# Attention ahead of two MLPs: another order of loads, of weight splitting and of the score products

**Profile.** One profiled execution on the slowest core, in us unless ns is written; L12 is line 12 of the kernel. 1 busy time (PEld: TensorE's weight loads), 2 busy tenths in 40 slices (PEclk: granted clock), 3 DMA queues, 4 the chain that ended last, 5 costly groups with the idle time before them and its releaser, 6 DMA issues.

```text
span 927.0 us, 15609 instructions
## 1 busy us (share of the span) xinstructions
PE 908.0 (98%) x5280; PEld 839.9 (91%) x5280; DVE 526.8 (57%) x1241; ACT 378.0 (41%) x886; POOL 195.0 (21%) x287
## 2 busy tenths in 40 slices
PE   6999899999999999999999999999999999999998
PEld 4666699999999999999999989998989999999997
DVE  7778744233233233233254688677677777676765
ACT  6888622223232222232222335444444444444433
POOL 6888886000000000000049940000000000000000
PEclk9999999999999999999999999999999999999999
DMA  6555440000000000000034300100100100100101
GB/s 200 151 175 175 145 137 1 1 0 0 0 0 0 0 0 0 0 0 0 1 115 135 114 2 1 34 0 0 34 0 0 34 0 0 34 0 0 35 1 35
DMA packets 25700, 36.12 MB, mean 39 GB/s; under 512 B 4672, under 2 KB 13376, under 8 KB 25664
## 3 DMA queue, kind: packets, MB, share of 16 engines
q1 hardware_dynamic: 25088, 35.14, 11.8%
q10 hardware_dynamic: 576, 0.52, 0.2%
HBM read 30.93 MB, written 4.72 MB: 38 GB/s over the span
## 4 chain that ended last, share of the span: by engine, by line
PE 91%; DMA 3%; DVE 2%; POOL 2%; issue 1%; SPq 0%; ACT 0%; DVEq 0%; ACTq 0%
PE psum L410 42%; PE psum L444 22%; PE psum L429 20%; DMA k_raw<-k_t 3%; PE psum L329 3%; PE psum L395 2%; POOL probs L291 1%; PE psum L363 1%; PE psum L366 1%; DMA win_raw<-w_in 0%; DVE g_lo L679 0%; DVE work L717 0%; POOL win_lo L297 0%; DVE probs L639 0%; PE psum L369 0%
## 5 line engine op out<-in xcount | busy, mean ns | idle before, releaser
L410 PE MATMUL psum<-xs,win_hi 128*128 (+1 forms) x1536 | 391.3, 335 | 0.0
L410 PEld LDWEIGHTS psum<-xs,win_hi 128*128 128x128 f32 x1536 | 279.6, 188 | 8.2
L410 PE MATMUL psum<-xs,win_lo 128*128 (+1 forms) x768 | 257.8, 336 | 0.0
L516 ACT ACTIVATE g_hi<-work 128x384 fp32r<-128x384 f32 x192 | 101.0, 526 | 220.8 <-DVE work L696 154.0
L686 DVE SCALAR_TENSOR_TENSOR work<-psum,work 128x384 f32<-128x384 f32 x96 | 53.5, 557 | 172.0 <-ACT work L521 171.8
L679 DVE TENSOR_TENSOR g_lo<-work,g_hi 128x384 fp32r<-128x384 f32 x192 | 117.5, 612 | 57.4 <-ACT g_hi L516 57.4
L410 PEld LDWEIGHTS psum<-xs,win_lo 128*128 128x128 f32 x768 | 144.1, 188 | 0.0
L444 PE MATMUL psum<-g_hi,wout_hi 128*128 128x384 f32 x384 | 128.3, 334 | 0.0
L444 PE MATMUL psum<-g_lo,wout_hi 128*128 128x384 f32 x384 | 128.3, 334 | 0.0
L444 PE MATMUL psum<-g_hi,wout_lo 128*128 128x384 f32 x384 | 128.3, 334 | 0.0
L521 ACT ACTIVATE work<-psum 128x384 f32<-128x384 f32 x96 | 47.2, 491 | 192.1 <-PE psum L410 192.1
(11 more groups left out here) (58 smaller groups left out, 976.7 us busy)
## 6 DMA issues: line engine op xcount, KB each, us to landing
win_raw<-w_in SPq DMA_DIRECT2D x32, 256.0 KB, 3.0
wout_raw<-w_out SPq DMA_DIRECT2D x32, 256.0 KB, 3.2
q_raw<-q_t SPq DMA_DIRECT2D x16, 288.0 KB, 3.7
k_raw<-k_t SPq DMA_DIRECT2D x16, 288.0 KB, 4.3
v_raw<-v_main SPq DMA_DIRECT2D x16, 256.0 KB, 3.0
out<-x SPq DMA_DIRECT2D x10, 192.0 KB, 1.9
out<-x SPq DMA_DIRECT2D x12, 128.0 KB, 1.7
out<-x SPq DMA_DIRECT2D x10, 64.0 KB, 1.6
```

Source lines behind the costliest of these rows:

```text
L410: last = pe.matmul(o, wi[:, f, w], xs[:, bass.ds(par, 1), part, k, :], start=(k == 0 and n == 0), stop=(k == DT - 1 and n == 2))
L516: act.activation(g_hi[:, f % HID_RING, :], work2[:, f % 2, :], ACT.Copy).then_inc(g_hi_ready, 1)
```

**Timings so far.**

| what | before |
|---|---|
| time, median of 3 runs | 928.05 us (927.29 to 929.48) |
| time of the profiled execution | 928.97 us |
| span of the profile | 927.0 us |
| TensorE busy (matmul) | 908.0 us, 98% |
| VectorE / ScalarE / GpSimd busy | 526.8 / 378.0 / 195.0 us |
| TensorE busy from 0 to 20 us | 12.2 us |
| TensorE busy from 60 to 80 us | 19.13 us |
| TensorE busy from 100 to 120 us | 17.10 us, granted clock 0.91 |
| one split of a slab on GpSimd | 0.62 us + 1.27 us |
| one pair's scaling on GpSimd, nine units | 3.84 us |

**Computes.**

```python
scores = scale * np.matmul(q, k.transpose(0, 1, 3, 2))
bias = slopes[:, None, None] * (-np.abs(rel).astype(np.float32))[None, :, :]
mask = (rel >= 0) & (rel < window)          # window = 128
scores = np.where(mask, scores + bias[None], -1000000000.0)
attn = softmax(scores)
x = (attn @ v) as tokens x 512
h = np.maximum(x @ w_in, 0.0);  x = h * h @ w_out        # first MLP
h = x @ w_in2;  g = h * np.cos(h);  out = g @ w_out2     # second MLP
```

**Change tried.** The loads of the first q, k and weight slabs get a new order; the first q and k come in two transfers each, those of k from ScalarE's queue; q and k of pair p+2 are issued ahead of v of pair p, and slab p+4 behind them instead of slab p. GpSimd splits two slabs in each of the first two slots, and slab s+2 in slot s after that. All scores of a pair are made at the start of its slot; the tail unit becomes unit 0 and comes first from pair 1 on. In the three slots that drain attention, the values product and `hidden` stand ahead of the transposes.

```diff
--- before.py
+++ after.py
@@ -30,13 +30,14 @@
 
 PAIRS = B * H // 2
 UNITS = 9
-TAIL = 4
+TAIL = 0
 KEY0 = [0, 0, 128, 256, 384]
 KEYS = [128, 256, 256, 256, 192]
 LO = [128, 0, 0, 0, 0]
 SCORE_COL = [0, 128, 0, 256]
 QK_RING, V_RING, PROBS_RING = 2, 3, 3
 EARLY_UNITS = [7, 7, 9, 9]
+GROUP_OF = [[1, 2, 2, 2, 2, 3, 3, 3, 3], [2, 1, 1, 1, 1, 3, 3, 3, 3]]
 NEVER = 8e9 * 32
 
 
@@ -46,6 +47,8 @@
 AHEAD = 3
 SPLIT_AT = [5, 7, 9, 11]
 EARLY_WOUT = 4
+EARLY_WIN = 4
+FIRST = 256
 LATE = 2
 
 PIECES = []
@@ -146,6 +149,8 @@
         bias_pool = sem("bias_pool")
         qk_landed = [sem(f"qk_landed{i}") for i in range(QK_RING)]
         v_landed = [sem(f"v_landed{i}") for i in range(V_RING)]
+        q_first = sem("q_first")
+        k_first = sem("k_first")
         scores_ready = sem("scores_ready")
         biased = sem("biased")
         exp_ready = sem("exp_ready")
@@ -185,11 +190,15 @@
 
         def unit_of(i, h):
 
-            return TAIL if i == 4 else 2 * i + h + (i > 1)
+            return TAIL if i == 4 else 1 + 2 * i + h
 
         def tile_of(u):
 
-            return (4, 0) if u == TAIL else divmod(u - (u > TAIL), 2)
+            return (4, 0) if u == TAIL else divmod(u - 1, 2)
+
+        def order_of(p):
+
+            return [0, 1, 2, 3, 4, 5, 6, 7, 8] if p else [1, 2, 3, 4, 0, 5, 6, 7, 8]
 
         def score_of(u):
 
@@ -225,6 +234,9 @@
                 sp.dma_start(q_raw[:, r, :], q_t[p]).then_inc(qk_landed[r], 16)
                 sp.dma_start(k_raw[:, r, :], k_t[p]).then_inc(qk_landed[r], 16)
 
+            def load_win(f):
+                sp.dma_start(win_raw[:, f, :], w_in1[f]).then_inc(win_landed[f], 16)
+
             def load_v(p):
                 r = p % V_RING
                 if p >= V_RING:
@@ -234,13 +246,21 @@
                 sp.dma_start(v_raw[r][:, :, 0:4, :], v_main[p]).then_inc(v_landed[r], 16)
                 sp.dma_start(v_raw[r][0:64, :, 4, :], v_tail[p]).then_inc(v_landed[r], 16)
 
-            load_qk(0)
+            sp.dma_start(q_raw[:, 0, 0:FIRST], q_t[0, :, 0:FIRST]).then_inc(q_first, 16)
+            sp.dma_start(q_raw[:, 0, FIRST:S], q_t[0, :, FIRST:S]).then_inc(qk_landed[0], 16)
+            load_win(0)
             load_qk(1)
+            load_win(1)
+            load_v(0)
+            for f in range(2, EARLY_WIN):
+                load_win(f)
             for p in range(PAIRS):
-                load_v(p)
-                sp.dma_start(win_raw[:, p, :], w_in1[p]).then_inc(win_landed[p], 16)
                 if p + 2 < PAIRS:
                     load_qk(p + 2)
+                if p > 0:
+                    load_v(p)
+                if p + EARLY_WIN < FT:
+                    load_win(p + EARLY_WIN)
 
 
             sp.wait_ge(biased, UNITS * PAIRS)
@@ -296,11 +316,13 @@
                 pool.wait_ge(w_hi_ready, order)
                 pool.tensor_tensor(lo[:, f, :], raw[:, f, :], hi[:, f, :].bitcast(F32), ALU.subtract).then_inc(ready, 1)
 
+            done = 0
             for s in range(PAIRS + 1):
                 if s >= 1:
                     normalise(s - 1)
-                if s < FT:
-                    split_weight(0, s, win_hi, win_lo, win_raw, win_landed, win_ready, s + 1)
+                for f in range(done, min(FT, 2 * s + 2 if s < 2 else s + 3)):
+                    done = f + 1
+                    split_weight(0, f, win_hi, win_lo, win_raw, win_landed, win_ready, done)
 
 
             order = FT
@@ -329,21 +351,24 @@
                     last = pe.matmul(out, q, k_raw[d, r, KEY0[i]:KEY0[i] + KEYS[i]], start=True, stop=True)
                 return last
 
-            def first_scores(p):
-
-                pe.wait_ge(qk_landed[p % QK_RING], 32 * (p // QK_RING + 1))
-                if p > 0:
-                    pe.wait_ge(biased, UNITS * (p - 1) + TAIL)
-                scores(p, 0)
-                scores(p, 1).then_inc(scores_ready, 1)
-
-            def other_scores(p):
+            def all_scores(p):
 
                 if p >= 4:
                     pe.wait_ge(x_ready, p - 3)
                 if p > 0:
+                    pe.wait_ge(biased, UNITS * (p - 1) + 5)
+                    pe.wait_ge(qk_landed[p % QK_RING], 32 * (p // QK_RING + 1))
+                    scores(p, 4).then_inc(scores_ready, 1)
+                else:
+                    pe.wait_ge(q_first, 16)
+                    pe.wait_ge(k_first, 16)
+                scores(p, 0)
+                scores(p, 1).then_inc(scores_ready, 1)
+                if p > 0:
                     pe.wait_ge(biased, UNITS * p)
-                scores(p, 4).then_inc(scores_ready, 1)
+                else:
+                    pe.wait_ge(qk_landed[0], 32)
+                    scores(p, 4).then_inc(scores_ready, 1)
                 scores(p, 2)
                 scores(p, 3).then_inc(scores_ready, 1)
 
@@ -381,7 +406,7 @@
                 pe.wait_ge(v_landed[r], 32 * (p // V_RING + 1))
                 if p > 0:
                     pe.wait_ge(x_ready, p)
-                pe.wait_ge(biased, UNITS * min(p + 3, PAIRS - 1) + TAIL + 1)
+                pe.wait_ge(biased, UNITS * min(p + 3, PAIRS - 1) + 1)
                 moves = [
                     (0, 0, 0, 256, lambda h: m[:, h, 0:256], True, False),
                     (1, 0, 128, 256, lambda h: m[:, h, 256:512], False, False),
@@ -456,25 +481,23 @@
 
             pe.sem_inc(y_done, HID_RING)
 
-            first_scores(0)
             for s in range(PAIRS + 3):
                 if s < PAIRS:
-                    other_scores(s)
+                    all_scores(s)
+                else:
+                    values(s - 3)
+                    hidden(0, s - PAIRS, 0)
                 if s == 2:
                     pe.wait_ge(pool_consts, 2)
                     pe.wait_ge(dve_consts, 2)
                 if 2 <= s < PAIRS + 2:
                     transposes(s - 2, 0)
                     transposes(s - 2, 1)
-                if s >= 3:
+                if 3 <= s < PAIRS:
                     values(s - 3)
-                if s + 1 < PAIRS:
-                    first_scores(s + 1)
                 if 2 <= s < PAIRS + 2:
                     transposes(s - 2, 2)
                     transposes(s - 2, 3)
-                if s >= PAIRS:
-                    hidden(0, s - PAIRS, 0)
             with pe.Fori(0, BLOCKS - 1) as t:
                 mlp_block(t, 0, 0)
             mlp_block(BLOCKS - 1, 0, 1)
@@ -487,8 +510,9 @@
             def exponent(p, u):
 
                 r = p % 2
-                act.wait_ge(biased, UNITS * p + u + 1)
-                if p >= 2 and u == 0:
+                n = order_of(p).index(u)
+                act.wait_ge(biased, UNITS * p + n + 1)
+                if p >= 2 and n == 0:
                     act.wait_ge(guard_ready, p - 1)
                 m = probs_of(p, u)
                 act.activation(m, m, ACT.Exp, bias=neg_max[:, r, u:u + 1], scale=-1.0,
@@ -559,19 +583,21 @@
                     act.activation(x[:, slab, bass.ds((t - BLOCKS) * N + off, w)], psum[:, Y_BANK + c, col:col + w],
                                    ACT.Copy).then_inc(out_act, 1)
 
+            act.dma_start(k_raw[:, 0, 0:FIRST], k_t[0, :, 0:FIRST]).then_inc(k_first, 16)
+            act.dma_start(k_raw[:, 0, FIRST:S], k_t[0, :, FIRST:S]).then_inc(qk_landed[0], 16)
             for s in range(PAIRS + 3):
                 if s >= 3:
                     copy_pt(s - 3, 2)
                 if s < PAIRS:
-                    for u in range(0, TAIL):
+                    for u in order_of(s)[0:5]:
                         exponent(s, u)
+                if s == PAIRS:
+                    split_first()
                 if 2 <= s < PAIRS + 2:
                     copy_pt(s - 2, 0)
                 if s < PAIRS:
-                    for u in range(TAIL, UNITS):
+                    for u in order_of(s)[5:]:
                         exponent(s, u)
-                if s == PAIRS:
-                    split_first()
             act.sem_inc(out_act, 1)
             relu_step(0, 0, 0)
             for f in range(1, LATE):
@@ -621,11 +647,11 @@
                     dve.tensor_scalar(bias_tail[D * h:D * h + D, d, :], distance[0:D, 0:192],
                                       -slope_of(2 * d + h) / SCALE, None, ALU.mult).then_inc(bias_dve, 1)
 
-            def bias_scores(p, u):
+            def bias_scores(p, n, u):
 
                 r, d = p % 2, p % (H // 2)
                 i, h = tile_of(u)
-                if u == 0:
+                if n == 0:
                     if p < H // 2:
                         dve.wait_ge(bias_dve, 2 + 2 * (d + 1))
                         if p > 0:
@@ -634,7 +660,7 @@
                         dve.wait_ge(exp_ready, UNITS * (p - 1))
                     if p >= PROBS_RING:
                         dve.wait_ge(transposed, 4 * (p - PROBS_RING + 1))
-                dve.wait_ge(scores_ready, 3 * p + (1 if u < TAIL else 2 if u == TAIL else 3))
+                dve.wait_ge(scores_ready, 3 * p + GROUP_OF[p == 0][u])
```

(15 more changed lines are left out.)

**Outcome.** The edit saved 0.62% of the run time.

The kernel after takes 922.68 us, median of 4 runs (922.62 to 922.82), beside 928.59 us for the kernel before (927.29 to 929.48). The ratio is 0.9938, 95% interval 0.9921 to 0.9955. The span of the profiled execution fell from 927.0 to 920.9 us.

What follows compares the result with a forecast made beforehand. Attention, the first 130 us, was taken as a pipeline bound by TensorE's own work once DMA waits go, the MLP behind it as TensorE-bound. 928.05 - 3.5 (slots) - 2.5 (drain) + 0.5 (start) = 922.5 us, range 919.0 to 926.5.

Steps and rivals of the forecast that it cites:

- loads issued behind a v that waits: In attention's slots, the late k was issued behind a v waiting for an old values product; the new order puts it first.
- the slots: Twelve attention slots between values products, 80.26 us, 6.69 us each: to fall to about 6.4 us, 3.5 us less.
- the drain: End of attention: GpSimd wait and most of the slow stretch go, transposes in short turns cost; net about 2.5 us less.
- the start: Start of attention: VectorE's first bias about 1 us earlier, but nearly 2 us more on GpSimd; estimated 0.5 us lost.
- both waits on loads: In the slots, the DMA waits for late k and for GpSimd's slabs should both go.
- the 2.60 us wait for GpSimd: At attention's end TensorE waits 2.60 us for GpSimd's normalisation, held behind a late slab; this wait was to go.
- the slow values product: Values product after the GpSimd wait at attention's end, 3.25 us against 1.96 elsewhere; most of this slow stretch was to go.
- no splits are left in the last slots: At attention's end, the reason given for the 2.60 us GpSimd wait going: GpSimd's splitting is finished before the last slots.
- the short turns: In the drained slots, transposes and their copies alternate in short turns with VectorE, put at 0.7 us lost per slot.
- VectorE's first bias: At the start, smaller first q and k transfers were to bring VectorE's first bias forward by about 1 us.
- the doubled splitting: At the start, doubled slab splitting ahead of the second normalisation was to put nearly 2 us on GpSimd.
- The way to the other side: In the slots, VectorE's copy of x stretches each to 7.1 us, 4.9 us more, kernel 931 us; 0.07 chance of slower.

**Why the prediction was right, and which of its terms were off.**

The prediction was 922.5 us, with a range of 919.0 to 926.5; measured were 922.68 us. The cause that it named, loads issued behind a v that waits, is the right one. That the time came out within 0.2 us is luck: terms that were off in opposite directions met. By the profiles the slots gained 5.30 us (predicted 3.5), the drain 0.56 us (predicted 2.5), and the start gained 0.41 us (predicted a loss of 0.5).

**The main cause.** The kernel became faster because the weight slabs are issued four pairs earlier, and q and k ahead of v instead of behind it, so that neither is late any more when SyncE's queue waits for an old values product before it issues v. The queue's own waits did not shrink (51.4 us between 20 and 104 us with the new load order alone, 53.6 us before). The order of the loads alone takes the kernel before from 928.01 to 919.89 us (ratio 0.9923, 0.9905 to 0.9940), more than the whole change gives (928.59 to 922.68 us). Issuing only the slabs four ahead takes it from 927.38 to 922.49 us; issuing only q and k ahead of v leaves it at 929.04 us. So the slab that GpSimd waited for is the larger part, and the earlier k counts once the slabs are in time. With the old drain order the rest of the change adds 0.85 us to the load order (919.04 against 919.89 us).

**The slots.** The prediction said that both waits on loads go and that a slot falls from 6.69 to about 6.4 us, 3.5 us less over twelve. They went, and the slot is 6.25 us on average, 6.19 us undisturbed: 5.30 us less. The term was too small because 6.4 us stood above the 6.33 us of an undisturbed slot, without a reason given (0.07 us, twelve times), and because scores in one piece also make TensorE's own work shorter, which the sum left out. With the new loads and the old two-piece scores all slots take 6.33 us; in the kernel after, a pair's scores begin at 82.64 us and its slot's transposes at 84.84 us, 2.20 us later, where the two pieces took 0.85 + 1.53 = 2.38 us before. Where the shape of the weights changes, TensorE's weight loads mostly stand idle for 0.17 to 0.33 us, and two pieces have one such change more; that this is the whole of the difference was not tried. The weight loads of one slot of the kernel after:

```profile
82.64 0.19 PEld L351 LDWEIGHTS psum<-k_raw,q_raw 64*64 64x64 f32 x4 [0.23 <-DVE x L691]
83.11 1.39 PEld L351 LDWEIGHTS psum<-k_raw,q_raw 64*128 64x128 f32 x16 [0.28 <-issue]
84.83 0.86 PEld L388 LDWEIGHTS psum<-ident,probs 128*128 128x128 f32 x8 [0.33 <-issue]
85.86 1.82 PEld L420 LDWEIGHTS psum<-pt,v_raw 128*64 128x64 f32 x24 [0.17 <-issue]
87.75 0.42 PEld L391 LDWEIGHTS psum<-ident,probs 128*128 128x128 f32 x4
```

The Trainium skill, TensorEngine Tiling (Array Packing), section Key Properties, says that a change of tiling mode drains TensorE; the idle times at three of the five changes of a slot (0.17, 0.28 and 0.33 us) agree with it. A fourth (0.23 us) is put down to a wait for VectorE, and behind the values product, the fifth, no idle time stands in the rows.

**The drain.** The prediction said that the 2.60 us wait for GpSimd and the slow values product behind it go, less 0.7 us for each drained slot in which transposes and copies now take short turns: net 2.5 us less. That sum does not follow from its own figures: the wait and the slow product give at most 2.60 + (3.25 - 1.96) = 3.89 us, and 3.89 - 3 x 0.7 is 1.8 us. The first half is right in kind: with the slab in time and the old drain order the drain takes 21.55 us where it took 25.81 us, 4.26 us less. It is the slab's coming in time that does it, and not, as the prediction said, that no splits are left in the last slots: with one split in each slot up to the last, the changed kernel has no such wait either (drain 25.55 us against 25.25 us). This is the step that failed: the short turns, put at 3 x 0.7 = 2.1 us, cost 3.5 us of waits (three of 0.90, two of 0.40 us), and the net was 0.56 us. In the new order the four transposes of a slot follow each other, then the next slot's values product waits for the last copy (0.69 us on VectorE) with nothing between. With the old drain order put back, the changed kernel takes 919.04 instead of 922.68 us; without this loss the forecast of 922.5 us would have been 3.5 us too high.

**The start.** The prediction counted 0.5 us lost. VectorE's first bias comes at 5.85 instead of 7.79 us, more than the 1 us predicted, and the first values product 0.41 us earlier instead of later. The cost of the doubled splitting was right in kind: without it the first values product comes another 1.16 us earlier. But no gain of the smaller first transfers can be seen there: the first values product begins at 22.04 us with them and the scores in one piece, and at 21.95 us with the new load order, whole transfers and scores in two pieces. The smaller transfers were not tried alone.

**The way to the other side** was that VectorE, whose copy of x lets the next slot's scores begin, would stretch the slot to 7.1 us. It did not: VectorE is busy 18.30 us of 20, the next scores' first weight load stands idle for 0.23 us until its copy of x is done, and the slot is 6.19 us. It is close to being the limit, though: in one slot of the twelve TensorE waits 0.41 us for a copy of VectorE, and the slot takes 6.81 us.

**What stays open.** With q and k alone ahead of v the profile shows the second product 3.1 us earlier than before, but ten runs show no gain. A profile of one of the slower executions would be needed. Open too is why VectorE's small operation on the row sums takes 0.67 us in the changed kernel and 0.17 us in the kernel before, and why k waits less when only the slabs are issued earlier.

**What to carry to other kernels.**

A queue issues in order, so one transfer whose issue waits for a buffer holds up all behind it: put those whose consumers come first, and whose buffers are already free, ahead of it, or issue them several turns earlier. The queue's waits need not shrink for that. Try each part of a combined change by itself. Here one part gave 8.1 us, another took 3.6 us back, and the sum looked like a plain success. When a pipeline drains, keep a long product between two short ones that wait for each other's copies.

**What the runs showed of the hardware.**

The spread of times was wider in kernels with late slabs. The three kernels in which each slab was issued behind the v of its own pair spread over 4.2 to 5.4 us in 10 to 15 runs (before 925.74 to 930.38, scores in one piece 926.84 to 931.04, q and k first 925.91 to 931.28). The kernel after and the one with the new loads alone spread over 0.2 to 0.3 us, that with the old drain order over 0.6 us, each in only 4 runs, where the kernel before spread over 2.2 us. That late loads cause the spread is not shown: the changed kernel with the old splits has all its loads in the new order and still spread over 2.3 us in 5 runs, and the slabs ahead alone over 2.9 us in 6.

A wait can cost more than its length, as the granted clock can fall behind it, but it need not. Behind the 2.60 us wait of the kernel before, which ended at 109.52 us, the clock fell from 2.4 to 1.2 GHz for some microseconds; behind one of 2.06 us, up to 17.42 us, in the kernel after as well (windows: us; busy PE, PEld, DVE, ACT, POOL; clock; DMA share; GB/s; the kernel before first):

```profile
110.00:112.00 2.00, 2.00 (x16) 1.32 (x16) 1.28 (x3) 1.73 (x4) 1.03 (x2) 0.76 1.04 393
112.00:114.00 2.00, 2.00 (x20) 1.73 (x17) 2.00 (x2) 0.52 (x2) 1.92 (x3) 0.50 0.53 202
```
```profile
16.00:18.00 2.00, 0.58 (x4) 0.60 (x5) 1.85 (x9) 2.00 (x8) 1.92 (x3) 0.90 0.92 313
18.00:20.00 2.00, 2.00 (x12) 1.13 (x10) 0.69 (x1) 1.73 (x7) 2.00 (x4) 0.50 0.73 253
20.00:22.00 2.00, 2.00 (x18) 1.68 (x16) 0.93 (x7) 0.78 (x3) 2.00 (x6) 0.75 0.00 0
```

Behind a wait of 1.86 us at the same place, up to 17.82 us, in the changed kernel with the old drain order and in that with the old splits, the clock stayed at 1.00. With q and k alone ahead of v, a longer wait, 3.06 us up to 23.53 us, left it at full speed, while that of 2.44 us in the same run did not:

```profile
22.00:24.00 2.00, 0.47 (x4) 0.47 (x5) 0.94 (x6) 0.36 (x2) 2.00 (x6) 1.00 0.70 247
24.00:26.00 2.00, 2.00 (x24) 1.54 (x24) 0.69 (x1) 1.78 (x6) 1.92 (x3) 1.00 0.02 6
...
106.00:108.00 2.00, 1.56 (x12) 1.21 (x14) 0.36 (x1) 0.81 (x2) 1.29 (x3) 0.86 0.93 237
108.00:110.00 2.00, 2.00 (x16) 1.43 (x14) 2.00 (x4) 1.43 (x4) 1.58 (x2) 0.50 0.97 365
```

So removing such a wait can return more than its own length. In the drain of the kernel before TensorE waits 2.60 + 0.30 us; with the loads alone in the new order it waits 0.75 + 0.46 us, 1.69 us less, and the drain is 3.31 us shorter. The other 1.6 us went with the slow products behind the wait, of which the values product alone took 3.25 instead of 1.96 us.
